# Gate columns folded into the output weights, activations stationary, and the first inputs of the rational stage made earlier

### What is the reference?

```python
x = attention(q, k, v, a_re, a_im)            # 3072 tokens x 384
h = x @ w_in                                  # 384 -> 2048
P = a[0] + a[1] * h + a[2] * h2 + a[3] * h3
Q = 1.0 + np.abs(b[0]) * np.abs(h) + np.abs(b[1]) * h2
g = P / (Q + 1e-06)
x2 = g @ w_out                                # 2048 -> 384
skip_score = x2 @ w_skip                      # compute only where > 0
logits = x2 @ w_gate                          # 8 experts, argmax and softmax
out = x2, plus gate * (relu(x2 @ w1[e]) @ w2[e]) where computed
```

### Which lines change?

1. `w_out` gets ten more columns: w_out times the gate's eight columns, w_out times w_skip, and a zero column (W = 394). They are made in attention: the host passes a transposed copy of `w_out` as another input; SP loads it (3 MB) into qT's space behind the loads of coefficients and gate weights, right after the second `load_a`; PE multiplies in `fold_gate` (48 float32 matmuls) ahead of batch 0's transposes; ACT copies the result to `folded` ahead of its first `copy_transposes`, and later into w_out_raw, ahead of rounding `w_out`.
2. `second_product` has g stationary and the weights moving: four token tiles t times three combinations, 394 columns each. The result is by token, logits included: `transpose_rows`, `copy_rows` and `logits` are gone, and `evacuate` writes `rows` directly (ACT tiles 0 and 2, DVE tiles 1 and 3).
3. Routing moves up: `choose` in slot 5, `choose_first` 6, `settle` 7, `ranks` and `place_rows` 8, scatters 9 to 11.
4. pA takes four PSUM banks instead of three, so pR has one buffer: `invert` of block u waits for `g_ready` of u - 1.
5. The first x (`load_x0`, `round_x0`, `split_x0`) and the coefficients (`coef_scalar`, `coef_vector`) are made in attention's last batch: SP's load ahead of `load_w_in`; ACT's part after `copy_outputs` of chunk 0, DVE's after `mask(i, 2)`. ACT's wait for the last stores moves from the end of attention into the rational stage, for ACT, POOL and SP. POOL's memset of `rows` is gone.

```diff
+    W = DM + NE + 2
+    WI, WO, W1, EW = KD * DF, NF * W, KD * DE, KD * DE + NE_F * DM
     PIECES = {KD: 3, NF: 4}
...
-    def round_weights(act, n):
+    def round_weights(act, n, folded):
 
         act.wait_ge(w_in_loaded if n < PIECES[KD] else w_out_loaded, 16)
+        if n == PIECES[KD]:
+            nc.scalar.copy(w_out_raw[:, :, DM:W], folded[:, :, :]).then_inc(fold_placed, 1)
+            act.wait_ge(fold_placed, 1)
         raw, hi, lo = all_pieces[n]
         nc.scalar.copy(hi, raw).then_inc(w_rounded, 1)
 
...
+    def load_coef(sp):
+        for n in range(4):
+            sp.dma_start(coef[:, n:n + 1], a[n:n + 1].unsqueeze(0).broadcast_to([P, 1])).then_inc(coef_loaded, 16)
+        for n in range(2):
+            sp.dma_start(coef[:, 4 + n:5 + n], b_[n:n + 1].unsqueeze(0).broadcast_to([P, 1])).then_inc(coef_loaded, 16)
+        with nc.allow_non_contiguous_dma(reason="the gate's weights, once"):
+            for k in range(KD):
+                sp.dma_start(wg[:, k, 0:NE], w_gate[k * P:(k + 1) * P, :]).then_inc(gate_loaded, 16)
+                sp.dma_start(wg[:, k, NE:NE + 1], w_skip[k * P:(k + 1) * P].unsqueeze(1)).then_inc(gate_loaded, 16)
+
+    def load_cols(sp, to):
+        sp.dma_start(to, w_out_cols.rearrange("(k p) f -> p k f", p=P)).then_inc(cols_loaded, 16)
+
+    def fold_gate(pe, cols, to, ready):
+
+        pe.wait_ge(cols_loaded, 16)
+        pe.wait_ge(gate_blank, 1)
+        pe.wait_ge(gate_loaded, 2 * KD * 16)
+        for f in range(cols.shape[2] // P):
+            for k in range(KD):
+                last = nc.tensor.matmul(to[:, f * (NE + 2):(f + 1) * (NE + 2)], cols[:, k, f * P:(f + 1) * P], wg[:, k, :],
+                                        start=(k == 0), stop=(k == KD - 1))
+        last.then_inc(ready, 1)
+
+    def load_x0(sp, loaded):
+        sp.dma_start(xT, x_cols[:, 0:GT].rearrange("(k p) t -> p k t", p=P)).then_inc(loaded, 16)
+
+    def round_x0(act, rounded):
+        nc.scalar.copy(xT_hi[0], xT).then_inc(rounded, 1)
+
+    def split_x0(ready):
+        nc.vector.tensor_tensor(xT_lo[0], xT, xT_hi[0].bitcast(f32), ALU.subtract).then_inc(ready, 1)
+
+    def coef_scalar(act):
+        act.wait_ge(coef_loaded, 6 * 16)
+        nc.scalar.activation(coef[:, 4:6], coef[:, 4:6], ACT.Abs).then_inc(coef_ready, 1)
+        act.wait_ge(coef_ready, 2)
+        nc.scalar.activation(root[:, 1:2], root[:, 0:1], ACT.Ln).then_inc(coef_ready, 1)
+        act.wait_ge(coef_ready, 3)
+        nc.scalar.activation(root[:, 1:2], root[:, 1:2], ACT.Exp, scale=0.5).then_inc(coef_ready, 1)
+
+    def coef_vector(dve):
+        V = nc.vector
+        dve.wait_ge(coef_ready, 1)
+        V.tensor_scalar(root[:, 0:1], coef[:, 5:6], TINY, None, ALU.max).then_inc(coef_ready, 1)
+        dve.wait_ge(coef_ready, 4)
+        V.reciprocal(root[:, 2:3], root[:, 1:2]).then_inc(coef_ready, 1)
+        dve.wait_ge(coef_ready, 5)
+        V.scalar_tensor_tensor(root[:, 2:3], root[:, 2:3], coef[:, 5:6], root[:, 1:2],
+                               ALU.mult, ALU.add).then_inc(coef_ready, 1)
+        dve.wait_ge(coef_ready, 6)
+        V.tensor_scalar(root[:, 2:3], root[:, 2:3], 0.5, None, ALU.mult).then_inc(coef_ready, 1)
+
...
+                if b == 0:
+                    ahead["load_coef"](sp)
+                    ahead["load_cols"](sp, w_cols)
...
+            for n in range(2):
+                sp.wait_ge(x_stored[n], (NC // 2 + 1) * 32)
+            ahead["load_x0"](sp, ahead["x0_loaded"])
...
+                    if c == 0 and not follow:
+                        ahead["coef_scalar"](act)
+                        act.wait_ge(k_ready, B)
+                        act.wait_ge(ahead["x0_loaded"], 16)
+                        ahead["round_x0"](act, ahead["x0_rounded"])
...
+            act.wait_ge(fold_ready, 1)
+            nc.scalar.copy(folded[:, :, :].rearrange("p f g -> p (f g)"), pG[:, 0:NF * GATES])
             copy_transposes(0, 0)
             copy_transposes(0, 1)
             batches(step)
-            for n in range(2):
-                act.wait_ge(x_stored[n], (B * (NC // 2) + 1) * 32)
...
+                if not follow:
+                    ahead["coef_vector"](dve)
+                    dve.wait_ge(ahead["x0_rounded"], 1)
+                    dve.wait_ge(transposed, B * 2 * NG)
+                    ahead["split_x0"](ahead["x0_ready"])
...
+            ahead["fold_gate"](pe, w_cols, pG, fold_ready)
...
-        pR = [pb(f"pR{n}") for n in range(2)]
+        pA = [pb(f"pA{n}") for n in range(TT)]
...
-        ROUTE_T, ROUTE_LOGITS, ROUTE_PICK, ROUTE_SETTLE, ROUTE_RANK, ROUTE_PLACE, NEXT_X = 5, 9, 9, 11, 12, 12, 13
+        ROUTE_PICK, ROUTE_SETTLE, ROUTE_RANK, ROUTE_PLACE, NEXT_X = 5, 7, 8, 8, 13
         ROUTE_DONE = 2
         SCATTERS = ((0,), (1,), (2, 3))
-        ACT_KS, DVE_KS = (0, 2), (1,)
+        ACT_TS, DVE_TS = (0, 2), (1, 3)
...
-            nc.gpsimd.memset(rows[:, :, :, :].rearrange("p a t r -> p (a t r)"), 0.0).then_inc(token_ready, 1)
+            ahead["wait_stored"](pool)
...
-                act.wait_ge(g_ready, u + RT - 1)
-                nc.scalar.activation(pR[f % 2][:, :], logq[:, f % 2, :], ACT.Exp, scale=-1.0).then_inc(inv_ready, 1)
+                act.wait_ge(g_ready, u + RT)
+                nc.scalar.activation(pR[:, :], logq[:, f % 2, :], ACT.Exp, scale=-1.0).then_inc(inv_ready, 1)
...
+                rows_free(act, n, par)
                 act.wait_ge(g_used, unit_of(n, NF - 1) + 1 + RG)
-                act.wait_ge(logits_ready, n + 1)
-                for k in ACT_KS:
-                    nc.scalar.mul(x2T[:, k, :], pA[k][:, :], -1.0).then_inc(x2_act, 1)
+                for t in ACT_TS:
+                    nc.scalar.mul(rows[:, par, t, :], pA[t][:, 0:W], -1.0).then_inc(rows_act, 1)
...
-            def evacuate(n):
-
+            def evacuate(n, par):
+
+                rows_free(dve, n, par)
                 dve.wait_ge(g_used, unit_of(n, NF - 1) + 1 + RG)
-                dve.wait_ge(logits_ready, n + 1)
-                for k in DVE_KS:
-                    V.tensor_scalar(x2T[:, k, :], pA[k][:, :], -1.0, None, ALU.mult).then_inc(x2_dve, 1)
+                for t in DVE_TS:
+                    V.tensor_scalar(rows[:, par, t, :], pA[t][:, 0:W], -1.0, None, ALU.mult).then_inc(rows_dve, 1)
 
...
+            def choose(n, par):
+
+                wait_rows(dve, n)
+                logits = rows[:, par, :, DM:DM + NE + 1]
...
-                for k in range(KD):
+                for t in range(TT):
                     if f == 0 and not (isinstance(n, int) and n == 0):
-                        if k in ACT_KS:
-                            pe.wait_ge(x2_act, (n - 1) * len(ACT_KS) + (ACT_KS.index(k) + 1))
+                        if t in ACT_TS:
+                            pe.wait_ge(rows_act, (n - 1) * len(ACT_TS) + (ACT_TS.index(t) + 1))
                         else:
-                            pe.wait_ge(x2_dve, (n - 1) * len(DVE_KS) + (DVE_KS.index(k) + 1))
-                    ks = slice(k * P, (k + 1) * P)
-                    T.matmul(pA[k][:, :], w_out_hi[:, f, ks], g_hi[:, f % RG, :], start=(f == 0), stop=False)
-                    T.matmul(pA[k][:, :], w_out_hi[:, f, ks], g_lo[:, f % RG, :], start=False, stop=False)
-                    last = T.matmul(pA[k][:, :], w_out_lo[:, f, ks], g_hi[:, f % RG, :],
+                            pe.wait_ge(rows_dve, (n - 1) * len(DVE_TS) + (DVE_TS.index(t) + 1))
+                    ts = slice(t * P, (t + 1) * P)
+                    T.matmul(pA[t][:, 0:W], g_hi[:, f % RG, ts], w_out_hi[:, f, :], start=(f == 0), stop=False)
+                    T.matmul(pA[t][:, 0:W], g_hi[:, f % RG, ts], w_out_lo[:, f, :], start=False, stop=False)
+                    last = T.matmul(pA[t][:, 0:W], g_lo[:, f % RG, ts], w_out_hi[:, f, :],
                                     start=False, stop=(f == NF - 1))
                 last.then_inc(g_used, 1)
...
```

More of the change, by code:

```diff
@@ L189, in _attention_phase @@
+def _attention_phase(nc, q, k, v, a_re, a_im, x_cols, arena, consts, weights, ahead):
     f32 = mybir.dt.float32
@@ L307, in _attention_phase @@
         state_ready = sem("state_ready")
-        x_stored = [sem(f"x_stored{n}") for n in range(2)]
+        x_stored = ahead["x_stored"]
         act_step = sem("act_step")
@@ L613, in step @@
                         for n in W_PIECES[c]:
-                            weights["round"](act, n)
+                            weights["round"](act, n, folded)
                     if scan_follows and c == 1:
@@ L1081, in _, with _rational_phase @@
                     last.then_inc(sums_ready, 1)
-def _rational_phase(nc, x_cols, arena, a, b_, w_gate, w_skip, out, sorted_rows, consts, weights, routing):
+def _rational_phase(nc, x_cols, arena, experts, out, sorted_rows, consts, weights, routing, ahead):
     f32, u32 = mybir.dt.float32, mybir.dt.uint32
@@ L1346, in _ @@
             act.sem_inc(scatters_done, 1)
-            act.wait_ge(coef_loaded, 6 * 16)
```

(27 more changed lines are left out.)

206 lines of the change are left out of this document (101 added, 105 removed).

### What does the profiler show before the change?

How to read it: one execution, slowest core, us unless ns; L and a number is a source line. 1 busy time by engine, 2 the same in 40 slices (tenths; PEclk the granted TensorE clock), 3 DMA queues, 4 the chain that set the end, 5 groups by cost and what they waited for, 6 DMA issues and landing times. The chain is left out here.

```text
span 945.3 us, 11819 instructions
## 1 busy us (share of the span) xinstructions
PE 677.5 (72%) x3962; PEld 567.6 (60%) x3963; DVE 721.4 (76%) x1032; ACT 562.6 (60%) x884; POOL 329.8 (35%) x316
## 2 busy tenths in 40 slices
PE   0001269557866866954999999999998999999940
PEld 0001168547755855943887877776786787777630
DVE  4999987998999595444878688768769877876741
ACT  5041573358254336635888868877877886886510
POOL 0000026004500000022656547546645754754611
PEclk9999977778777878987999999999999999999965
DMA  7200311250023005621001001001000000000011
GB/s 250 100 0 0 150 51 44 91 146 30 18 60 116 18 17 131 221 68 34 1 1 34 35 1 34 1 35 35 1 33 6 28 33 1 1 1 34 0 68 38
DMA packets 49859, 46.46 MB, mean 49 GB/s; under 512 B 29760, under 2 KB 44608, under 8 KB 47616
## 3 DMA queue, kind: packets, MB, share of 16 engines
q1 hardware_dynamic: 37920, 40.14, 13.0%
q10 hardware_dynamic: 9984, 4.72, 2.1%
q0 software_dynamic: 1888, 0.81, 0.3%
HBM read 34.62 MB, written 15.79 MB: 53 GB/s over the span
## 5 line engine op out<-in xcount | busy, mean ns | idle before, releaser
L1313 POOL TENSOR_TENSOR quad<-quad,hsq 128x512 f32<-128x512 f32 x96 | 124.9, 1301 | 140.3 <-ACT hsq L1374 140.2
L1305 POOL TENSOR_TENSOR g_lo<-g,g_hi 128x512 fp32r<-128x512 f32 x96 | 127.6, 1329 | 50.3 <-ACT g_hi L1399 50.3
L1487 DVE SCALAR_TENSOR_TENSOR num<-g,coef,pR 128x512 f32<-128x512 f32 x96 | 71.7, 747 | 94.8 <-ACT pR L1393 92.6
L1640 PE MATMUL pH<-xT_hi,w_in_hi 128*128 128x512 f32 x288 | 116.0, 403 | 32.9 <-DVE xT_lo L1594 18.8
L1656 PE MATMUL pA<-g_hi,w_out_hi 128*128 128x512 f32 x288 | 119.3, 414 | 6.0 <-DVE x2T L1507 4.3
L1658 PE MATMUL pA<-g_hi,w_out_lo 128*128 128x512 f32 x288 | 116.7, 405 | 0.0
L1657 PE MATMUL pA<-g_lo,w_out_hi 128*128 128x512 f32 x288 | 116.6, 405 | 0.0
L1641 PE MATMUL pH<-xT_lo,w_in_hi 128*128 128x512 f32 x288 | 114.0, 396 | 0.0
L1642 PE MATMUL pH<-xT_hi,w_in_lo 128*128 128x512 f32 x288 | 113.3, 393 | 0.0
L1373 ACT ACTIVATE quad<-pH,coef 128x512 f32<-128x512 f32 x96 | 66.1, 688 | 69.7 <-PE pH L1642 69.7
L890 PE MATMUL pT<-ident,tilde 128*96 128x128 f32 x192 | 35.9, 349 | 78.3 <-DVE tilde L705 29.7
(11 more groups left out here) (213 smaller groups left out, 1588.8 us busy)
## 6 DMA issues: line engine op xcount, KB each, us to landing
qin<-in_q_dram SPq DMA_DIRECT2D x4, 1152.0 KB, 8.2
vt<-in_v_dram SPq DMA_DIRECT2D x24, 192.0 KB, 4.1
kin<-in_k_dram SPq DMA_DIRECT2D x4, 1152.0 KB, 5.2
x_cols<-xout ACTq DMA_DIRECT2D x48, 96.0 KB, 2.1
out_dram<-rows SPq DMA_DIRECT2D x6, 768.0 KB, 3.5
...
```

Source lines behind the costliest of these rows:

```text
L1305: nc.gpsimd.tensor_tensor(g_lo[:, f % RG, :], g[:, f % RG, :], g_hi[:, f % RG, :].bitcast(f32), ALU.subtract).then_inc(g_split, 1)
L1313: nc.gpsimd.tensor_tensor(quad[:, t, :], quad[:, t, :], hsq[:, t, :], ALU.add).then_inc(quad_ready, 1)
L1487: scaled = mark(V.scalar_tensor_tensor(top_, g[:, e % RG, :], coef[:, 0:1], r, ALU.add, ALU.mult))
L1640: T.matmul(pH[f % 2][:, :], w_in_hi[:, k, fs], xT_hi[:, par, k, :], start=(k == 0), stop=False)
```

### How long did it take before?

| | us |
|---|---|
| median of 3 runs (lowest, highest) | 947.91 (945.24, 950.44) |
| the profiled execution's own time | 946.96 |
| its span, first to last instruction | 945.3 |
| busy PE / DVE / ACT / POOL | 677.5 / 721.4 / 562.6 / 329.8 |
| mean granted TensorE clock | 0.897 |

### What happened to the run time?

Run time went down by 5.3%.

The kernel after takes 897.41 us (median of 4 runs, 893.04 to 902.72), the kernel before on the same chip 946.58 (944.65 to 950.44): a ratio of 0.947, 95% interval 0.942 to 0.951. In a second measurement it was 0.942 (0.938 to 0.946). The prediction was 903. The profiled execution took 895.83 us, 51.1 less than that of before; its span is 894.1, 51.2 less.

A forecast was written before the change was run, and what follows sets the result against it. PE was taken to bound the rational stage, nearly half of the span. Terms -20.8 + 0.4 - 9.8 - 0.5 - 13.0 = -43.7 from 946.96 gave 903 us; forecast 896 to 912, range 890 to 925.

The forecast's parts named there:

- the columns: Second product: twelve matmuls of 394 columns at 0.184 us instead of nine of 512, slot 4.28 us (+0.09).
- the 10 us after the last product: After the last product: evacuation copies, then `choose` directly, without transposes and logits; -9.8 us.
- the start: Start of the rational stage: earlier barrier and inputs made ready in attention gain 15.1 us, net -13.0 with the last batch.
- the cover of the fold: Attention's start: PE's 96 passes, 21 us, fit in its idle time until 90.01; cost nothing, without the cover 21.
- the loop over pR: Rational stage, one pR buffer: loop of 3.96 us instead of 3.16, below the slot of 4.28; +0.8 once in group 0.
- the stage: Rational stage, first matmul to last slot: 429.1 us against 449.9, -20.8.
- the last batch: Attention's last batch: ACT's extra work on x delays weight pieces 4.2 us; 2.1 reaches the last output, bounds 0.5 and 5.
- cheaper still: Rival: 0.179 us a matmul, stops in slots 8 to 11 hidden, no cost in the last batch; 888 us, chance 0.07.
- Stops by routing: PE's stops in slots 4, 8, 10, 11 of a group: 1.03, 1.58, 0.81, 1.27, sum 4.7 us against some 11 before.
- The recurrence: Routing slots: DVE's nums 3.16 us apart plus extras 3.99, 2.39, 2.38; PE may start slot k + 2 2.65 after num k.
- a rival of +24: Rational stage: handover 0.5 us dearer makes the pR loop 4.5 and the bound; +24, 927 us, chance 0.13.
- The ranks' part: After the last product: ranks, 1.9 us, may take 0.9 at a higher clock; -0.5 taken, 0 to -1.

The follow-up runs named there:

- wide512: Kernel after, with the second product's moving side 512 columns wide again instead of 394 in blocks 0 to 14 of the hidden dimension: 940.73 us, 0.989.

### Why was the prediction right, and where it missed?

The direction, the mechanism and five of the terms held: the columns, the 10 us after the last product, the start, the cover of the fold and the loop over pR (two nums without extra work between them are 755.88 - 751.93 = 3.95 apart, 3.96 by the sum). That the time came within 6 us of 903 is in part luck: the stage was 8 us shorter than its term and the last batch 1.7, and 3.4 us of attention's spread went the other way. Of the rival "cheaper still" (888) most came true: 0.180 a matmul, no stops in slots 10 and 11, hardly a cost in the last batch; slot 8 kept its stop.

- *Second product.* 0.180 measured, 0.184 taken: the surplus over 0.164 isn't a fixed 0.020 a matmul, it scales with the columns. That makes 0.03 a slot, 3 us of the 8. The Trainium skill, "TensorE: Matmul & The Clock Gate", section "Back-to-back issue gap", would have it at 167 ns; these rows show 180. Its section "The mechanism", by which the loads would have come on top, has 21 hidden loads a slot against it.
- *Stops by routing: the step that failed.* Slots 4 and 8 were put at 1.03 and 1.58 and measured 1.17 and 1.75. Those of 0.81 and 1.27 in slots 10 and 11 aren't there, 2.1 us in each of 5 groups. The recurrence wasn't wrong, its inputs were: with 1.15 and 1.49 for `settle` and `place_rows` it puts num 8 at slot 8 + 2.74 + 3.16 + 1.15 = 7.05 and lets slot 10 start at 9.70, where PE is ready at 10.14, and slot 11 at 14.4, just where PE is. I had carried durations over as properties of the instructions when they were those of a meeting with POOL. Of these 10.4 us 4.8 were spent again: 1.5 in slots 4 and 8, 1.4 in group 3, the rest, 0.1 to 0.2 each, in slots 0, 11 and 15. Group 3 is 1.4 longer than its neighbours in every profile with the new second product but that of `wide512`: DVE starts a num 1.6 behind the inverse that it waited for (637.06). In each of these ten profiles an 8 KB transfer of the kind "instruction" starts 2.2 to 2.4 us ahead of that num (636.3 here); whether that is the cause isn't shown. Timeline of the kernel after:

```profile
636.46 0.60 ACT L1503 ACTIVATE pR<-logq 128x512 f32<-128x512 f32 x1 [0.36 <-DVE g L1590]
...
638.67 0.75 DVE L1577 SCALAR_TENSOR_TENSOR num<-g,coef,pR 128x512 f32<-128x512 f32 x1 [2.24 <-issue]
```

- *Slot 9 of the kernel before.* The prediction read its 4.1 us of surplus as logits and a wait for ACT's copies. PE had no wait there: the logits take 777.95 - 775.36 = 2.6, and of the nine matmuls of the second product behind them most ran at the lower of the clock's two levels, 1.2 GHz, 779.43 - 779.00 = 0.43 apart, which costs 1.4 to 1.5. By the windows the granted clock is 0.50 from 778.4 to 781.8. It fell so behind the logits of groups 2 to 5, not in group 1, whose slot 9 is 6.87. In the kernel after it is 1.00 from 427 to 863.8. So nearly 6 of the 28.7 us of the stage are clock. The sum took the whole of the old stage away and has them by that, without naming them. Timeline of the kernel before:

```profile
777.95 0.48 PE L1656 MATMUL pA<-g_hi,w_out_hi 128*128 128x512 f32 x1
...
779.00 0.63 PE L1656 MATMUL pA<-g_hi,w_out_hi 128*128 128x512 f32 x1
779.43 0.63 PE L1657 MATMUL pA<-g_lo,w_out_hi 128*128 128x512 f32 x1
```

- *One pR.* Put at 0.8 once, with a rival of +24. No loop bound the kernel, but the sum missed a gain in the kernel before, by phase alone.
- *After the last product.* -9.8 as worked out. The ranks' part was put at -0.5: choice to placing fell from 4.44 to 3.76. Another 1.0 up to the end of the span I haven't traced.
- *Last batch.* +2.1 predicted, +0.4 measured. Counted from the batch's first matmul, ScalarE's first weight piece is 3.8 late (4.2 predicted), the second 1.3 and the last xout 0.4: its waits took the rest up. In attention before it stand 3.4 us that the sum had at nothing, no more than its spread.
- *Fold.* 96 passes in 20.65 us from 63.4 on, over by 84.0, and the first transposes start at 90.5 against 90.0: the cover held.
- *The chances.* Those outside 890 to 925 add up to 0.06 + 0.065 + 0.07 = 0.195, and not to 0.18.
